# A wide block's second own key pair is scored on 256 of its 512 columns, and the other columns come through memory as transposes of the first own pair

## The diff under test

In the wide blocks except block 0 (19 of 28), the first own pair keeps its full scores. Its two tiles are also turned, for the columns that are the second own pair's keys, into a shelf of `mirror` (two transposes of 128x256), stored in a new tensor `own{n}` and loaded into the other half of the second own pair's columns. The second own pair is scored, and passed through relu and square, on 256 columns only. Its place in the order of the steps moves back to the sixth (p = 5), and other pairs move up; in parts 0, 1 and 2 a turned pair now stands second. The waits of the cast, the rounding and the transposes cover both the load and the square.

```diff
@@ -29,6 +29,7 @@
 SQ = 32
 SLOTS = 4
 SHELVES = 4
+OWN = -1
 CM = MODEL // P
 FT = FF // P
 FP = FT // 2
@@ -71,11 +72,11 @@
     return LATER if b else FIRST
 
 
-ORDER = ((0, 1, 2, 3, 4, 5, 6, 7, 8, 9, 10, 11, 12),
-         (2, 3, 4, 5, 0, 6, 7, 1, 8, 9, 10, 11, 12),
-         (4, 5, 0, 6, 7, 1, 8, 9, 2, 10, 11, 3, 12),
-         (6, 0, 7, 1, 8, 2, 9, 3, 10, 4, 11, 5, 12),
-         (8, 0, 1, 9, 2, 3, 10, 4, 5, 11, 6, 7, 12),
+ORDER = ((0, 2, 3, 4, 5, 1, 6, 7, 8, 9, 10, 11, 12),
+         (2, 4, 5, 0, 6, 3, 7, 1, 8, 9, 10, 11, 12),
+         (4, 6, 0, 7, 1, 5, 8, 9, 2, 10, 11, 3, 12),
+         (6, 0, 8, 1, 9, 7, 2, 10, 3, 11, 4, 5, 12),
+         (8, 0, 1, 10, 2, 9, 3, 4, 11, 5, 6, 7, 12),
          (10, 0, 1, 2, 3, 11, 4, 5, 6, 7, 8, 9, 12),
          (11, 0, 1, 2, 3, 4, 5, 6, 7, 8, 9, 10, 12))
 assert all(sorted(o) == list(range(PAIRS)) and o[LAST] == LAST for o in ORDER)
@@ -86,12 +87,24 @@
     return n % PER_BATCH
 
 
+def order_in(n):
+    return ORDER[part_of(n)] if n else tuple(range(PAIRS))
+
+
 def pair_at(n, p):
-    return ORDER[part_of(n)][p]
+    return order_in(n)[p]
 
 
 def place_of(n, k):
-    return ORDER[part_of(n)].index(k)
+    return order_in(n).index(k)
+
+
+def half_scored(n, p):
+    return n > 0 and WIDTHS[n] == 4 * P and pair_at(n, p) == 2 * part_of(n) + 1
+
+
+def half_turned(n, p):
+    return n > 0 and WIDTHS[n] == 4 * P and pair_at(n, p) == 2 * part_of(n)
 
 
 def computed(n, p):
@@ -99,7 +112,7 @@
 
 
 def turned(n, p):
-    return OWNER[pair_at(n, p)] > part_of(n)
+    return OWNER[pair_at(n, p)] > part_of(n) or half_turned(n, p)
 
 
 def squared_by_act(n, p):
@@ -119,14 +132,21 @@
 
 
 STEPS = [(n, p) for n in range(BLOCKS) for p in range(PAIRS)]
-GROUPS = [(n, k) for n in range(BLOCKS)
-          for k in dict.fromkeys(pair_at(n, p) // 2 if pair_at(n, p) < 10 else pair_at(n, p)
-                                 for p in range(PAIRS) if turned(n, p))]
+def group_key(n, p):
+    k = pair_at(n, p)
+    return OWN if half_turned(n, p) else k // 2 if k < 10 else k
+
+
+GROUPS = [(n, k) for n in range(BLOCKS) for k in dict.fromkeys(group_key(n, p) for p in range(PAIRS) if turned(n, p))]
 
 
 def group_of(n, p):
-    k = pair_at(n, p)
-    return GROUPS.index((n, k // 2 if k < 10 else k))
+    return GROUPS.index((n, group_key(n, p)))
+
+
+def tiles_in(g):
+    k = GROUPS[g][1]
+    return 1 if k == LAST else 4 if 0 <= k < 10 else 2
 
 
 def stores_in(g):
@@ -135,10 +155,11 @@
 
 def placed():
     at, shelves = 0, []
-    for _, k in GROUPS:
-        if k < 10:
+    for g in range(len(GROUPS)):
+        wide = tiles_in(g) == 4
+        if wide:
             at += at % 2
-        shelves.append((at % SHELVES, at % SHELVES + 1) if k < 10 else (at % SHELVES,))
+        shelves.append((at % SHELVES, at % SHELVES + 1) if wide else (at % SHELVES,))
         at += len(shelves[-1])
     return shelves
 
@@ -167,7 +188,8 @@
 
 def loads_through(n, p):
     q = n * PAIRS + p
-    return 16 * sum(2 if STEPS[i][1] == LAST else 1 for i in range(q % SLOTS, q + 1, SLOTS) if not computed(*STEPS[i]))
+    return 16 * sum(2 if STEPS[i][1] == LAST or half_scored(*STEPS[i]) else 1 for i in range(q % SLOTS, q + 1, SLOTS)
+                    if not computed(*STEPS[i]) or half_scored(*STEPS[i]))
 
 
 def total(n, p, of):
@@ -266,7 +288,7 @@
 BLANK = 448
 BLANKS_AFTER = 1
 
-def program(nc, first_all, z_win, z_all, v_all, u_win, conv_w, mirrored, out):
+def program(nc, first_all, z_win, z_all, v_all, u_win, conv_w, mirrored, own, out):
     with ExitStack() as ctx:
         def sb(name, shape, dt=F32, line=LINE):
             return ctx.enter_context(nc.sbuf_tensor(name, shape, dt, align_bytes=line))
@@ -410,11 +432,18 @@
 
         def attn_done(n, p):
 
+            loaded = mirror_loaded[slot(n, p)], loads_through(n, p)
             if not computed(n, p):
-                return mirror_loaded[slot(n, p)], loads_through(n, p)
+                return [loaded]
+            if half_scored(n, p):
+                return [loaded, (attn_squared, squares_through(n, p))]
             if squared_by_act(n, p):
-                return attn_squared, squares_through(n, p)
-            return attn_ready, products_through(n, p)
+                return [(attn_squared, squares_through(n, p))]
+            return [(attn_ready, products_through(n, p))]
+
+        def own_columns(a):
+
+            return a.rearrange("p (j x) -> p j x", j=4)[:, :, HALF:]
 
         def round_done(n, p):
 
@@ -433,9 +462,10 @@
         def group_view(g):
 
             n, k = GROUPS[g]
-            tiles = 1 if k == LAST else 2 if k > 9 else 4
+            tiles = tiles_in(g)
             at = 2 * WIDE * shelves_of(g)[0]
-            return mirror[:, at:at + WIDTHS[n] * tiles].rearrange("p (c t b) -> p c t b", t=tiles, b=SQ)
+            cols = 2 * P if k == OWN else WIDTHS[n]
+            return mirror[:, at:at + cols * tiles].rearrange("p (c t b) -> p c t b", t=tiles, b=SQ)
 
         def in_flight(n, p):
 
@@ -485,6 +515,12 @@
             if n == 0:
                 return (ps_s, ps_h, ps_av)[p % 3]
             return {0: ps_h, 1: ps_av, 3: ps_h}.get(p, ps_s) if n == 1 else ps_s
+
+        def scores_to(n, p, e):
+
+            if half_scored(n, p):
+                return scores_bank(n, p)[:, e, 0:2 * P].rearrange("p (j x) -> p j x", j=4)
+            return scores_bank(n, p)[:, e, 0:WIDTHS[n]]
 
         def av_bank(n):
 
@@ -550,9 +586,10 @@
                 tiles = group_view(g).shape[2]
                 run = tiles * SQ
                 first, col = STARTS[n], whole(n + OWNER[k] - part_of(n)) if k == LAST else 0
+                to = own[n] if half_turned(n, p) else mirrored[n + OWNER[k] - part_of(n)][first:first + WIDTHS[n]]
                 sp.wait_ge(mirror_ready, turned_through(n, p))
                 for j in range(stores_in(g)):
-                    rows = mirrored[n + OWNER[k] - part_of(n)][first:first + WIDTHS[n], col + j * run:col + j * run + run]
+                    rows = to[:, col + j * run:col + j * run + run]
                     sp.dma_start(rows.rearrange("(c a) k -> a c k", a=SQ),
                                  group_view(g)[j * SQ:j * SQ + SQ].rearrange("a c t b -> a c (t b)")
                                  ).then_inc(mirror_stored[shelves_of(g)[j % len(shelves_of(g))]], 16)
@@ -561,7 +598,7 @@
 
                 k, m = pair_at(n, p), n - part_of(n) + OWNER[pair_at(n, p)]
                 for g, (at, group) in enumerate(GROUPS):
-                    if at == m and OWNER[group if group > 9 else 2 * group] == part_of(n):
+                    if at == m and group != OWN and OWNER[group if group > 9 else 2 * group] == part_of(n):
                         for h, stores in stored_through(g):
                             sp.wait_ge(mirror_stored[h], stores)
                 sp.wait_ge(attn_split, n * PAIRS + p - SLOTS + 1)
@@ -574,6 +611,16 @@
                 rows = mirrored[n][2 * P * k:2 * P * k + 2 * P, cols]
                 sp.dma_start(attn[:, slot(n, p), :, cols], rows.rearrange("(e a) w -> a e w", e=2)
                              ).then_inc(mirror_loaded[slot(n, p)], 16)
+
+            def load_own(n, p):
+
+                for h, stores in stored_through(GROUPS.index((n, OWN))):
+                    sp.wait_ge(mirror_stored[h], stores)
+                sp.wait_ge(attn_split, n * PAIRS + p - SLOTS + 1)
+                for e in members(p):
+                    sp.dma_start(attn[:, slot(n, p), e, 0:WIDTHS[n]].rearrange("p (j x) -> p j x", j=4)[:, :, 0:HALF],
+                                 own[n][e * P:e * P + P].rearrange("a (j x) -> a j x", j=4)
+                                 ).then_inc(mirror_loaded[slot(n, p)], 16)
 
             def step(n, p):
 
@@ -592,6 +639,9 @@
                 at = ahead_of(n, p, AHEAD - 1 + SLOTS)
                 if at and not computed(*at):
                     load_mirror(*at)
+                at = ahead_of(n, p, AHEAD - 2 + SLOTS)
+                if at and half_scored(*at):
+                    load_own(*at)
                 if p == STORE_AT and n > 1:
                     store(n - 2)
 
@@ -624,8 +674,10 @@
                 b = batch_of(n)
                 if not any(computed(n, q) for q in range(p)):
                     pe.wait_ge(z_split, n + 1)
-                if part_of(n) == 0 and p % ZPAIRS == (1 if n == 0 and p < ZPAIRS else 0):
-                    pe.wait_ge(*split_done(place(b, "z", p // ZPAIRS)))
+                if part_of(n) == 0:
+                    k = pair_at(n, p) // ZPAIRS
+                    if pair_at(n, p) == 1 if n + k == 0 else not any(pair_at(n, q) // ZPAIRS == k for q in range(p)):
+                        pe.wait_ge(*split_done(place(b, "z", k)))
                 if bank_before(n, p):
                     pe.wait_ge(*scores_taken(*bank_before(n, p)))
                 at = pair_at(n, p) * P
@@ -635,8 +687,10 @@
                 for k, (w, z) in enumerate(((z_hi, 1), (z_lo, 0), (z_hi, 0))):
                     for e in members(p):
```

(29 more changed lines are left out.)

## The computation

```python
# z (4,3136,64), u and v (4,3136,256), w_in (256,1024), conv_w (3,1024), w_out (1024,256), float32
attn = np.maximum(scale * np.matmul(z, z.transpose(0, 2, 1)), 0.0) ** 2     # scale = 1/3136
x = u * np.matmul(attn, v)
h = np.maximum(x @ w_in, 0.0)
conv_out = sum(conv_w[k] * hp[:, k:k + S] for k in range(3))                # hp: h padded by one row at both ends
y = (h * (1.0 / (1.0 + np.exp(-conv_out)))) @ w_out
```

## Baseline

| | before |
|---|---|
| measured, median of 3 (us) | 1513.89 (1513.66 to 1514.03) |
| profiled execution, its own time (us) | 1515.26 |
| its span (us) | 1513.5 |
| TensorE matmul, busy share of the span | 100% |
| VectorE, ScalarE | 83%, 71% |
| granted TensorE clock, mean | 1.0 |
| chain that ended last: TensorE, VectorE, ScalarE | 97%, 2%, 1% |

### Its profile

One profiled execution on the slowest core, in us unless ns is written; L12 is line 12 of the kernel. 1 busy time (PEld: TensorE's weight loads), 2 busy tenths in 40 slices (PEclk: granted clock), 3 DMA queues, 4 the chain that ended last, 5 costly groups with the idle time before them and its releaser, 6 DMA issues.

```text
span 1513.5 us, 35661 instructions
## 1 busy us (share of the span) xinstructions
PE 1506.1 (100%) x14588; PEld 1387.6 (92%) x14588; DVE 1251.9 (83%) x1700; ACT 1069.8 (71%) x1739; POOL 5.0 (0%) x14
## 2 busy tenths in 40 slices
PE   9999999999999999999999999999999999999999
PEld 7778899999899889999999988999999998999998
DVE  8898787778988878687898987868789888777877
ACT  8776665678967666666896766666789676666667
POOL 0000000000000000000000000000000000000000
PEclk9999999999999999999999999999999999999999
DMA  6744443344544434335364443434436345353421
GB/s 204 210 109 119 115 131 114 98 143 127 160 121 111 116 103 134 115 102 154 118 168 114 109 114 107 121 115 119 141 114 177 106 109 142 89 139 101 123 89 44
DMA packets 266114, 187.02 MB, mean 124 GB/s; under 512 B 119008, under 2 KB 229088, under 8 KB 265952
## 3 DMA queue, kind: packets, MB, share of 16 engines
q1 hardware_dynamic: 265952, 184.75, 43.2%
HBM read 105.00 MB, written 79.70 MB: 122 GB/s over the span
## 4 chain that ended last, share of the span: by engine, by line
PE 97%; DVE 2%; ACT 1%; issue 0%; ACTq 0%; DVEq 0%
PE ps_av L722 53%; PE ps_h L752 17%; PE ps_y L778 17%; PE ps_s L638 7%; PE ps_y L722 1%; ACT attn L911 0%; PE ps_y L752 0%; PE ps_y L647 0%; PE ps_y L821 0%; PE ps_s L821 0%; DVE attn L1140 0%; PE ps_s L679 0%; PE ps_s L676 0%; PE ps_s L671 0%; DVE attn L1223 0%
## 5 line engine op out<-in xcount | busy, mean ns | idle before, releaser
L1187 DVE TENSOR_TENSOR attn_lo<-attn,attn_hi 128x1024 fp32r<-128x1024 f32 (+4 forms) x363 | 376.4, 1037 | 183.2 <-ACT attn_hi L926 181.9
L722 PE MATMUL ps_av<-attn_hi,v_hi 64*128 64x512 f32 (+2 forms) x2646 | 433.7, 360 | 1.7 <-DVE u_sb L1207 1.5
L722 PE MATMUL ps_av<-attn_hi,v_lo 64*128 64x512 f32 (+2 forms) x2646 | 432.4, 360 | 0.0
L722 PE MATMUL ps_av<-attn_lo,v_hi 64*128 64x512 f32 (+2 forms) x2646 | 431.7, 360 | 0.0
L911 ACT ACTIVATE attn<-ps_s 128x512 f32<-128x512 f32 (+2 forms) x322 | 170.7, 584 | 248.1 <-PE ps_s L638 246.6
L722 PEld LDWEIGHTS ps_av<-attn_hi,v_hi 64*128 64x128 f32 x2646 | 303.2, 185 | 23.4 <-issue 2.3
L722 PEld LDWEIGHTS ps_av<-attn_hi,v_lo 64*128 64x128 f32 x2646 | 298.2, 185 | 18.7
L722 PEld LDWEIGHTS ps_av<-attn_lo,v_hi 64*128 64x128 f32 x2646 | 296.5, 184 | 20.4 <-DVE attn_lo L1187 1.6
L926 ACT ACTIVATE attn_hi<-attn 128x1024 fp32r<-128x1024 f32 (+2 forms) x224 | 192.2, 859 | 14.6 <-PE ps_av L722 11.5
L778 PE MATMUL ps_y<-g_hi,w_hi 64*128 64x512 f32 (+2 forms) x832 | 187.4, 367 | 0.0
L778 PE MATMUL ps_y<-g_hi,w_lo 64*128 64x512 f32 (+2 forms) x832 | 187.3, 366 | 0.0
(11 more groups left out here) (143 smaller groups left out, 1916.4 us busy)
## 6 DMA issues: line engine op xcount, KB each, us to landing
mirrored<-mirror SPq DMA_DIRECT2D x160, 256.0 KB, 4.2
attn<-mirrored SPq DMA_DIRECT2D x80, 512.0 KB, 4.0
mirrored<-mirror SPq DMA_DIRECT2D x160, 128.0 KB, 2.3
attn<-mirrored SPq DMA_DIRECT2D x40, 320.0 KB, 3.1
attn<-mirrored SPq DMA_DIRECT2D x44, 256.0 KB, 2.9
u_sb<-u_win SPq DMA_DIRECT2D x20, 512.0 KB, 4.5
out<-y_sb SPq DMA_DIRECT2D x20, 512.0 KB, 4.7
raw<-v_all SPq DMA_DIRECT2D x36, 256.0 KB, 3.6
```

The costliest lines, as they stand in the source:

```text
L722: done = mm(av_bank(n)[:, c, 0:WIDTHS[n]], v[rows, j * MODEL + c * P:j * MODEL + (c + 1) * P], a[rows, 2 * part_slot(n, p) + e, 0:WIDTHS[n ...
L1187: dve.tensor_tensor(attn_lo[:, at:at + k, cols], attn[:, slot(n, p), 0:k, cols], attn_hi[:, at:at + k, cols].bitcast(F32), ALU.subtract).t ...
```

## Timing with the edit

Run time stayed within half a per cent, up by 0.24%.

| | before | after |
|---|---|---|
| measured, median (us) | 1514.05 (8 runs, 1513.66 to 1516.90) | 1517.93 (8 runs, 1517.51 to 1519.34) |
| span of the profiled execution (us) | 1513.5 | 1516.2 |
| PE, DVE, ACT busy (us) | 1506.1, 1251.9, 1069.8 | 1503.0, 1264.6, 1056.8 |

The ratio is 1.0024, with a 95% interval of 1.0014 to 1.0034: the change made the kernel 3.9 us slower, and the time lies 0.9 us above the range that was given.

What follows compares the result with a forecast made beforehand. The prediction took TensorE to bound the kernel: 6.5 us saved on scores, about 6 us of new waits at block starts eating the gain. It forecast 1513.0 us, range 1509.0 to 1517.0.

Steps and rivals of the forecast that it cites:

- The gain: TensorE, 19 blocks: three pairs of score matmuls shrink from 512 to 256 columns, 0.34 us a block, 6.5 us in all.
- The half transposes at the starts of blocks: VectorE, ahead of the next block's first split: two transposes delay it about 0.64 us; TensorE waits, about 6 us in all.
- the table of block starts: Margins before TensorE waits: 0.1 to 0.2 us into parts 0 and 1, about 0.6 into part 4, 1.1 into part 3.
- part 2: Starts of four blocks: the two transposes become idle TensorE in full, 4 x 0.64 us.
- part 4: Block starts with a margin of about 0.6 us: nearly no wait of TensorE expected.
- part 1: Block starts with a margin of 0.1 to 0.2 us: waits of 3 x 0.6 us expected.
- the way to slower: Every wide block pays 0.64 us because reordered, earlier transposes keep VectorE behind: 12.2 against 6.5, 1519.6 us; slower by over 0.2%: 0.13.
- the store and the load would not be waited for: The store and load have three steps before their data are used, so no wait was expected.

## Review

### Why the prediction was wrong

**The main cause of the outcome.** The halved scores gave back some 6 us, as they should, but VectorE's program, which runs in order, let TensorE wait longer than that in two places. Two transposes of 128x256 ahead of the first pair's split, at the start of a wide block, cost 6.9 us: with them moved right behind the split the kernel took 1511.05 us instead of 1517.93. The new order of the steps costs about 3 us in block 1 of the first batch: alone, with no other part of the change, it took 1517.30 us beside 1514.25. With both taken away (and the half scores of block 1 with them) the kernel took 1508.44 us.

**The gain: right.** The forecast was 0.34 us for each of 19 blocks, 6.5 us, from the distance of matmul pairs of 512 and of 256 columns. A wide block that starts without a wait (block 17) fell from 59.62 to 59.29 us. 19 x 0.33 = 6.3 us.

**The half transposes at the starts of blocks: mechanism right, size nearly.** The forecast read from the table of block starts that the third product waits for the split with 0.1 to 0.2 us to spare in parts 0 and 1, none in part 2, and added 0.5 to 0.64 us for each of ten blocks to about 6 us. In block 9 the split was pushed back by 0.68 us (489.09 - 488.41), and the measured cost was 6.9 us. Two terms were too small: part 4, for which nearly nothing was expected, waits too (block 18 took 58.44 us with the transposes ahead and 58.25 behind), and part 2 loses 61.93 - 61.20 = 0.73 us a block (block 16, ahead and behind). That VectorE has idle time (83% busy) was no help: with the same work behind the split instead of ahead of it, the 6.9 us were gone. The Trainium skill, page "PSUM — Partial Sum Buffer", section "Engine vs sequencer instructions", says that the queues of ScalarE, VectorE and GpSimdE are strictly first in, first out. The trace agrees: the split starts 0.68 us later, right behind the transposes, though the cast that it reads from had ended 1.8 us before (487.29, and 489.09).

**The step that failed: the new order was not priced.** The sum had a term for the block starts and none for the other pairs, which the new order moves as well; this put at nothing what measured 3.05 us. For part 1 it counted three blocks and left block 1 out, the one in the first batch. The order was named only in the way to slower, as a cost of every wide block, and the sentence that the store and the load would not be waited for looked at the new tensor's store and load alone. But moving a pair forward also moves its demand for a shelf of `mirror` forward, and its transposes ahead of a split that they stood behind. In block 1 pair 4's transposes came up at 55.8 us instead of 58.23, and stood idle until an older store had left the shelf, at 57.67 us; the split of the second pair came 3.6 us later than before (58.90 against 55.29; 1.91 of it the wait, 1.23 the transposes), and the weight load of TensorE that reads it waited 1.96 us. In the kernel before, the same transposes came up 0.43 us after the store had landed: so small a margin was there, but no wait showed it. In the later batches the new order costs nothing (block 15: 58.97 us with it, 59.07 without); in the second batch the store had landed 7.0 us before the transposes came up.

**The sum as it came out.** -6.3 (scores) + 6.9 (half transposes ahead of the split) + 3.05 (order, block 1) = +3.7 us; measured were +3.9. The forecast had -6.5, +5.9 and nothing. The 6.9 is itself the distance of two measured kernels; what tests the other two terms is the kernel with the transposes behind the split, -6.3 + 3.05 = -3.25 us, measured -3.2.

### What to carry to other kernels

Before work is put on an engine that isn't the bottleneck, look at which of its instructions the bottleneck waits for next, and how many tenths of a microsecond lie between; put the new work behind that instruction rather than ahead of it. A changed order of steps has to be priced by itself: each item that moves forward also asks earlier for its buffer, and a wait that didn't exist because the buffer was just free can appear, as it did here in the first batch alone. Read both margins from the timeline, for the first batch as well as for a steady one.

### What the runs showed of the hardware

In one execution a wait of TensorE was followed by a stretch at half its clock. In the profiled execution of the kernel with the half transposes behind the split, TensorE stood idle for 1.94 us in block 1, and some 1.2 us after it began again the granted clock fell to half, 1.2 GHz. Timeline of TensorE there:
```profile
60.34 0.73 PE L776 MATMUL ps_av<-attn_lo,v_hi 64*128 64x512 f32 x4 [1.94 <-DVE attn_lo L1254]
...
61.63 1.06 PE L776 MATMUL ps_av<-attn_hi,v_hi 64*128 64x512 f32 x4
62.48 1.06 PE L776 MATMUL ps_av<-attn_hi,v_lo 64*128 64x512 f32 x4
```
Stretches of that execution (us: PE, PEld, DVE, ACT, POOL busy, granted clock, DMA share, GB/s):
```profile
61.00:62.00 1.00, 1.00 (x10) 0.81 (x8) 1.00 (x3) 0.48 (x1) 0.00 (x0) 0.77 1.16 315
62.00:63.00 1.00, 1.00 (x8) 0.76 (x6) 1.00 (x3) 1.00 (x3) 0.00 (x0) 0.50 0.39 85
63.00:64.00 1.00, 1.00 (x8) 0.81 (x6) 1.00 (x2) 1.00 (x3) 0.00 (x0) 0.50 0.00 0
64.00:65.00 1.00, 1.00 (x6) 0.76 (x6) 1.00 (x2) 1.00 (x2) 0.00 (x0) 0.52 0.67 168
65.00:66.00 1.00, 1.00 (x12) 0.85 (x10) 1.00 (x2) 0.44 (x1) 0.00 (x0) 1.00 0.83 204
```
Groups of four matmuls of 512 columns start 0.85 us apart there instead of 0.46; four such distances, from 61.63 to 65.01 us, cost some 1.5 us. Of the ten executions of this kernel seven list a mean clock of 1.0 and took 1510.50 to 1511.12 us; three, this one (1512.26) among them, list 0.999 and took 1512.18 to 1512.32. The same 0.999 stands beside two of the eight executions of the changed kernel (1519.14 and 1519.34 us) and two of the ten with the new order alone (1518.00 and 1518.22), the other two kernels that have the wait in block 1. It stands beside none of the twenty of the kernel before that were taken with the experiments, and none of the five with both causes removed (for the 1516.90 us of the kernel before, in the first table, no clock is on record). That fits a wait that costs more than its length, but it isn't shown: only one trace with the lower clock was kept. The trace of the new order alone has a longer wait at the same place and shows no lower clock:
```profile
59.91 0.30 PEld L776 LDWEIGHTS ps_av<-attn_lo,v_hi 64*128 64x128 f32 x4 [2.88 <-DVE attn_lo L1252]
```
What decides between the two stays open.
